# An mLSTM, a gated MLP and a top-1 MoE on one core: the first chunk's order on DVE, PE and ACT

## What was changed

Five edits, all in what runs before and during the first chunk.

- DVE's prologue: the two scans come right after the memsets. `pair_is` follows them, `odd_head` comes after the last step of the maxima, `half_of` after the copy of the first k.
- PE's idle products: 10 instead of 9 at the start, 2 instead of 1 after the first transposes.
- The copy of x's last 64 columns in chunk 0 is ACT's (`last_third`) for both batches, for batch 0 behind the copies of batch 1's q and k, for batch 1 behind those of batch 0's chunk 1 and ahead of `projected(0)`. In the other chunks it stays on DVE.
- DVE subtracts w_in's block 1 not before `weigh_scores(1)` but after it and after `x_low(0)`, right ahead of block 2.
- PE does `contribute(1)` of chunk 0 ahead of `project_in(0)` instead of behind the next scores.

```diff
--- before.py
+++ after.py
@@ -279,6 +279,7 @@
         tmp_ok, x1_ok, x_sb, eo_sb, sg1_ok, sg_ok = (
             sem2(n) for n in ("tmp_ok", "x1_ok", "x_sb", "eo_sb", "sg1_ok", "sg_ok"))
         num_ok, den_ok = sem("num_ok"), sem("den_ok")
+        DENS = 4
         xt_ps, xt_sb, xt_lo, v_ps, v_sb, bn_ok = (
             sem2(n) for n in ("xt_ps", "xt_sb", "xt_lo", "v_ps", "v_sb", "bn_ok"))
         u_ps, u_sb = sem("u_ps"), sem("u_sb")
@@ -819,6 +820,10 @@
                 past(act, v_ps[b], c)
                 A.activation(xth[:, :, b, :], PS[4 * b + 1][:, 0:XW].rearrange("p (k t) -> p k t", k=KD),
                              ACT.Copy).then_inc(xt_sb[b], 1)
+
+            def last_third(b):
+                act.wait_ge(den_ok, DENS * (b + 1))
+                A.activation(xb[b][:, DM:XW], xb[b][:, 2 * P:DM], ACT.Copy).then_inc(x_sb[b], 1)
 
             def projected(b, c):
                 act.wait_ge(v_ps[b], c + 1)
@@ -870,6 +875,8 @@
                         decay(0, c + 1, 0)
                         decay(0, c + 1, 1)
                     projected_both(c - 1)
+                if c == 0:
+                    last_third(0)
                 x_turned(0, c)
                 if c == 0:
                     gate_exp(1, 0)
@@ -881,6 +888,8 @@
                     decay(0, 1, 1)
                 if c < NC - 1:
                     turned(0, c + 1)
+                    if c == 0:
+                        last_third(1)
                     projected(0, c)
                     if 1 <= c <= KD:
                         turned_wo(c - 1)
@@ -1057,21 +1066,13 @@
             link(V.memset(busy, 1.0))
             link(V.memset(ones, 1.0))
             link(V.memset(ends_[:, :, :, 0:1], NEG))
-            by_pair = identf[0:NCH, 0:NCH].rearrange("p (j r) -> p j r", r=2)
-            dve.wait_ge(c_id, 1)
-            link(V.tensor_reduce(pair_is, by_pair, AXX, ALU.add))
-            dve.wait_ge(c_exp, 1)
-            link(V.tensor_reduce(odd_head, by_pair.rearrange("p j r -> p r j"), AXX, ALU.add))
-            link(V.tensor_copy(half_of.rearrange("p (r t) -> p r t", r=2), odd_head.unsqueeze(2).to_broadcast([NCH, 2, 64])))
-
-
             dve.wait_ge(d_fi, GATES_IN)
             link(V.tensor_tensor_scan(floc, ones, fgate, 0.0, ALU.mult, ALU.add))
             link(V.tensor_tensor(arow, igate, floc, ALU.subtract))
             V.tensor_tensor_scan(amax, arow, arow, NEG, ALU.max, ALU.max).then_inc(rows_ok, 1)
-            dve.wait_ge(rows_ok, ROW_LOCAL)
-
-
+            by_pair = identf[0:NCH, 0:NCH].rearrange("p (j r) -> p j r", r=2)
+            dve.wait_ge(c_id, 1)
+            link(V.tensor_reduce(pair_is, by_pair, AXX, ALU.add))
             dve.wait_ge(g_t, G_ENDS)
             link(V.tensor_copy(ends_[:, :, :, 1:NC], PS[5][0:1, 0:2 * P].rearrange("p (k x) -> p k x", k=2)
                                [:, :, 0:(NC - 1) * BH].rearrange("p k (c h) -> p k h c", h=BH)))
@@ -1086,8 +1087,11 @@
             V.tensor_scalar(nend, mrow[:, P - 1:P], -1.0, None, ALU.mult).then_inc(rows_ok, 1)
 
 
+            dve.wait_ge(c_exp, 1)
+            link(V.tensor_reduce(odd_head, by_pair.rearrange("p j r -> p r j"), AXX, ALU.add))
             dve.wait_ge(k_ps[0], 1)
             V.tensor_copy(kt[0], PS[1]).then_inc(k_sb[0], 1)
+            link(V.tensor_copy(half_of.rearrange("p (r t) -> p r t", r=2), odd_head.unsqueeze(2).to_broadcast([NCH, 2, 64])))
 
             def opened(b, c):
 
@@ -1102,8 +1106,6 @@
                     weight = ep_of[b][:, g_, :, :]
                     V.tensor_tensor(weight, PS[4 * b + g_].rearrange("p (j t) -> p j t", t=P), weight,
                                     ALU.mult).then_inc(p_sb[b], 1)
-
-            DENS = 4
 
             def output(b, c):
                 dve.wait_ge(pv_ps[b], c + 1)
@@ -1132,8 +1134,9 @@
                 past(dve, xt_ps[b], c)
                 V.tensor_tensor(by_head(xb[b][:, 0:DM]), by_head(tmp)[:, :, 0:D],
                                 rden[b].unsqueeze(2).to_broadcast([P, H, D]), ALU.mult).then_inc(den_ok, 1)
-                dve.wait_ge(den_ok, DENS * (2 * c + b) + 4)
-                V.tensor_copy(xb[b][:, DM:XW], xb[b][:, 2 * P:DM]).then_inc(x_sb[b], 1)
+                if c > 0:
+                    dve.wait_ge(den_ok, DENS * (2 * c + b) + 4)
+                    V.tensor_copy(xb[b][:, DM:XW], xb[b][:, 2 * P:DM]).then_inc(x_sb[b], 1)
 
             def contribution(b, c):
 
@@ -1167,14 +1170,13 @@
                 output(0, c)
                 if c < NC - 1:
                     contribution(0, c)
-                if c == 0:
-                    dve.wait_ge(split_hi, 2)
-                    V.tensor_tensor(wil[:, 1, :], wi[:, 1, :], wih[:, 1, :].bitcast(fp32), ALU.subtract).then_inc(split_lo, 1)
                 weigh_scores(1, c)
                 if c > 0:
                     statistics(1, c - 1)
                 if c == 0:
                     x_low(0, c)
+                    dve.wait_ge(split_hi, 2)
+                    V.tensor_tensor(wil[:, 1, :], wi[:, 1, :], wih[:, 1, :].bitcast(fp32), ALU.subtract).then_inc(split_lo, 1)
                     dve.wait_ge(split_hi, KD)
                     low = wih[REM:P, KD - 1, :]
                     V.tensor_tensor(low, wi[REM:P, KD - 1, :], low.bitcast(fp32), ALU.subtract).then_inc(split_lo, 1)
@@ -1644,7 +1646,7 @@
             unit = identf.bitcast(bf16)
 
             pe.wait_ge(rv, 1)
-            warm(9, busy)
+            warm(10, busy)
             pe.wait_ge(c_id, 1)
             pe.wait_ge(rows_ok, ROW_LOCAL)
             last_c = (NC - 1) * BH
@@ -1652,7 +1654,7 @@
                 last = T.transpose(PS[5][0:1, k_ * P:k_ * P + last_c], t[0:last_c, P - 1:P], identf[0:last_c, 0:last_c])
             last.then_inc(g_t, 1)
             T.transpose(PS[4][:, 0:NCH], arow, identf[0:NCH, 0:NCH]).then_inc(g_t, 1)
-            warm(1, busy)
+            warm(2, busy)
             pe.wait_ge(rows_ok, ROW_CARRY)
             T.transpose(PS[5][0:NCH, 2 * P:2 * P + 1], carry_c, identf[0:1, 0:1]).then_inc(g_t, 1)
             pe.wait_ge(c_id, ID_PADS)
@@ -1692,12 +1694,15 @@
                 values(1, c)
                 if c < NC - 1:
                     turn_qk(0, c + 1)
+                if c == 0:
+                    contribute(1, c)
                 project_in(0, c)
                 if 1 <= c <= KD:
                     turn_wo(c - 1)
                 if c < NC - 1:
                     scores(0, c + 1)
-                    contribute(1, c)
+                    if c > 0:
+                        contribute(1, c)
                     if c == 0:
                         warm(2, unit)
                     turn_x1(1, c)
```

## The program it belongs to

```python
# mLSTM, B=2, H=8, S=768, D=40: gates i, f per position; C and n are the state
for t in range(S):
    m_new = maximum(f[t] + m, i[t])
    C = exp(f[t] + m - m_new) * C + exp(i[t] - m_new) * outer(v[t], k[t])
    n = exp(f[t] + m - m_new) * n + exp(i[t] - m_new) * k[t]
    y[t] = sigmoid(o[t]) * (C @ q[t]) / maximum(abs(n @ q[t]), 1)
# gated MLP, 320 -> 1024: h = relu(x @ w_in); u, v = halves of h
#   v normalised over its features, mixed over positions by w_spatial, + b_spatial
#   x2 = (u * v_s) @ w_out
# MoE: per position one of 8 experts (argmax of x2 @ w_gate, or the last one taken
#   if sigmoid(x2 @ w_local) >= 0.5); out = p[e] * (relu(x2 @ w1[e]) @ w2[e])
```

## Baseline

| | |
|---|---|
| median of 3 runs | 385.27 us (384.97 to 385.48) |
| the profiled execution: its own time, and its span from first to last instruction | 384.72 us, 383.0 us |
| PE busy | 361.5 us, 94% of the span |
| DVE, ACT, POOL busy | 286.0, 208.3, 193.7 us |
| chain that ended last, shares | PE 83%, DVE 8%, waits for nothing seen 3%, ACT 2% |
| mean granted clock of PE | 0.98 |

### Its profile

One profiled execution on the slowest core, in us unless ns is written; L12 is line 12 of the kernel. 1 busy time (PEld: TensorE's weight loads), 2 busy tenths in 40 slices (PEclk: granted clock), 3 DMA queues, 4 the chain that ended last, 5 costly groups with the idle time before them and its releaser, 6 DMA issues.

```text
span 383.0 us, 8025 instructions
## 1 busy us (share of the span) xinstructions
PE 361.5 (94%) x2407; PEld 310.4 (81%) x2407; DVE 286.0 (75%) x537; ACT 208.3 (54%) x454; POOL 193.7 (51%) x220
## 2 busy tenths in 40 slices
PE   7989999999999999999999987899999999999952
PEld 3968999999999899999998734678887888888842
DVE  4599786887887899353467684988889999998940
ACT  2775564564545561224021524777788778878820
...
GB/s 121 230 174 144 142 155 179 122 168 99 192 83 116 0 257 128 22 0 76 263 387 140 302 159 146 288 372 124 94 75 76 82 64 56 82 38 38 40 6 8
DMA packets 71490, 50.27 MB, mean 131 GB/s; under 512 B 52682, under 2 KB 63211, under 8 KB 71452
## 3 DMA queue, kind: packets, MB, share of 16 engines
...
...
## 4 chain that ended last, share of the span: by engine, by line
PE 83%; DVE 8%; issue 3%; ACT 2%; DMA 1%; POOL 1%; ACTq 1%; DVEq 1%; POOLq 0%
PE psum L1929 14%; PE psum L1729 13%; PE psum L1894 11%; PE psum L1612 6%; PE psum L1601 6%; PE psum L1809 5%; PE psum L1565 5%; PE psum L1906 4%; PE psum L1914 3%; PE psum L1555 3%; PE psum L1577 2%; PE psum L1584 2%; PE psum L1533 1%; PE psum L1526 1%; PE psum L1875 1%
## 5 line engine op out<-in xcount | busy, mean ns | idle before, releaser
L724 POOL TENSOR_TENSOR late<-w1m,late 128x512 fp32r<-128x512 f32 x47 | 65.0, 1398 | 20.9 <-ACT late L991 20.3
L1454 DVE TENSOR_TENSOR late<-arena,late 128x640 fp32r<-128x640 f32 x60 | 60.0, 1020 | 10.6 <-issue 5.0
L1929 PE MATMUL psum<-late,xt_high_low 128*128 128x320 f32 x300 | 56.6, 322 | 1.9 <-DVE xt_high_low L1449 1.5
L1729 PE MATMUL psum<-halves 128*128 128x384 f32 x288 | 54.5, 340 | 0.0
L991 ACT ACTIVATE late<-w1m 128x512 fp32r x62 | 38.9, 632 | 26.5 <-PE psum L1894 19.5
L1894 PE MATMUL psum<-late 128*128 128x512 f32 x180 | 50.1, 409 | 2.4 <-ACT late L981 1.2
L1929 PEld LDWEIGHTS psum<-late,xt_high_low 128*128 128x128 f32 x300 | 47.8, 195 | 2.5 <-DVE xt_high_low L1449 1.9
L1729 PEld LDWEIGHTS psum<-halves 128*128 128x128 f32 x288 | 49.4, 188 | 0.1
L1002 ACT ACTIVATE late<-arena 128x640 fp32r x60 | 44.2, 740 | 7.2 <-PE psum L1929 2.0
L1894 PEld LDWEIGHTS psum<-late 128*128 128x128 f32 x180 | 31.0, 188 | 11.2 <-POOL late L724 4.0
L578 POOL TENSOR_SCALAR early<-early 128x320 f32<-128x320 f32 x12 | 12.1, 1012 | 35.7 <-ACT early L814 35.7
...
## 6 DMA issues: line engine op xcount, KB each, us to landing
...
w1m<-in_moe_w_dram SPq DMA_DIRECT2D x8, 1024.0 KB, 10.3
...
arena<-in_moe_w_spatial_dram ACTq DMA_DIRECT2D x6, 384.0 KB, 3.8
...
```

The source lines that it names most:

```text
L724: g.tensor_tensor(w1l[k % 2], w1m[:, ds(e * 2 * FF + k % 2 * FF + k // 2 * 512, 512)], w1h[k % 2].bitcast(fp32), ALU.subtract).then_inc(m_ ...
L1454: V.tensor_tensor(w2l[:, i * QW:(i + 1) * QW], w2s[:, ds(e * NFT * DM + i * QW, QW)], w2h[:, i * QW:(i + 1) * QW].bitcast(fp32), ALU.subtr ...
L1729: last = T.matmul(PS[n % 4][:, 0:HALF], v_[s_][:, dt * P:(dt + 1) * P], w_[half][:, s_ * HALF:(s_ + 1) * HALF], start=s_ == 0 and i == 0, ...
L1929: last = T.matmul(PS[5][:, 0:DM], h_[m // 4][:, m % 4 * P:(m % 4 + 1) * P], w_[:, m * DM:(m + 1) * DM], start=m == 0 and h_ is hsh and w_ ...
```

## Forecast, written ahead of the run

From 33 us on the kernel was taken as a queue of PE work. Scans 0.6, early clock 1.4 and order 0.7 sum to 2.7 us earlier, from 385.27 to 382.6 us; range 381.4 to 384.6.

## Timing with the edit

Change in run time: -0.57%.

The changed kernel takes 382.95 us (median of 17 runs, 381.10 to 386.30 but for one of 882.91), the kernel before 385.40 us in the same series (17 runs, 383.65 to 387.81). The ratio on record is 0.9943, 95% interval 0.9920 to 0.9966 (the two medians divide to 0.9936): faster by 0.6%. The forecast was 382.6 us. The profiled execution of the changed kernel took 381.16 us with a span of 379.4, against 384.72 and 383.0 before, so the two profiled executions lie 3.6 us apart and the medians 2.45.

The account below looks back on a forecast made before the run.

Parts of the forecast that it names:

- PE's event: Start of PE's first products of chunk 1, batch 0 (L1565), where gains are counted: 33.26 us before, 30.6 forecast.
- Scans first: DVE's prologue: the scan starts when both gates have landed, 4.1 instead of 4.72 us, 0.6 us earlier (bounds 0 to 1.2).
- The clock at the start: PE's start: two more idle products bring 2.4 GHz before 7.3 us; 1.4 us gained by batch 1's scores.
- w_in landing at 14.2: ACT's conversions of w_in wait for its load, so batch 1's scores start no earlier than about 18.5 us.
- the clock rises as late as before: Rival at PE's start: gap not quite closed, only 1.3 us gained, event at 32.0, 384.0 us; chance 25%.
- The x copy and the weighing: Chunk 0: batch 1's weighing starts at once, 19.8 instead of 23.07 us; values at 20.4; ACT's copy takes 0.25.
- w_in's low part: DVE's two subtractions in chunk 0, slowed beside POOL, done at 25.8 us (bounds 23.9 and 26.8; before 26.79).
- full alternation: DVE's two subtractions and POOL's instructions taking turns by the port rule, so the low part is done at 25.8 us.
- The row of L1172 alone: DVE's two subtractions priced at 1.21 and 1.08 us without hindrance from POOL, done at 23.9 us.
- Contribution ahead: PE in chunk 0: 1.05 us of contribution fills the wait before the projection, ends at 25.7, costs nothing.
- To the event: DVE bounds: 3.9 us from low part to weighing at 29.7, then ACT's copies; event at 30.6, PE idle 0.8.
- The second rival: Low clock follows PE's new 0.8 us idle after the projection: 1.7 of 2.7 us lost, 384.3 us; chance 12%.

Follow-up runs that it names:

- e3: The kernel before with only the new order of the first chunk, old start (late scans, 9 and 1 idle products); 384.44 us, ratio 0.9979.
- e11: The kernel before with only the scans first, 9 and 1 idle products and the old order; 384.51 us, ratio 0.9974.
- e1: The changed kernel with 9 and 1 idle products again instead of 10 and 2; 382.97 us, ratio 0.9940.
- e4: The changed kernel with the subtraction for w_in's block 1 back ahead of batch 1's weighing; 383.03 us, ratio 0.9954.
- e2: The kernel before with the new start alone (scans first, 10 and 2 idle products), old order; 383.39 us, ratio 0.9963.
- e10: The kernel before with only 10 and 2 idle products instead of 9 and 1, late scans, old order; 384.17 us, ratio 0.9968.
- e5: The changed kernel with batch 1's contribution back behind the next scores; 385.96 us, ratio 0.9992.
- e7: e4 without the two idle products ahead of batch 1's scores; 384.89 us, ratio 0.9948.
- e9: e4 with ACT's gate exponential and w_in's last high part ahead of x's high part; 383.54 us, ratio 0.9945.

## Afterwards

### Why the prediction was right

Forecast and range held: 382.95 us for 382.6. What held of the mechanism is its frame: the start delivers PE's event earlier, the distance behind it stays, and no low clock stood between the event and 363 us in the profiled execution. That the median came out so near is partly luck, since two misses cancel: the event came 0.9 us earlier than the sum had it, and the median gained 1.1 us less than the profiled pair. Point by point, by the prediction's numbers:

1. **Scans first.** Taken at 4.1, measured 4.03: the gate loads set it, as the bracket of the row says.
2. **The clock at the start.** "I take it that the rise comes before 7.3 us": 5.42. From the first transposes of q to the scores of batch 0 it is 3.17 us (6.96 to 10.13); the working had 3.1. The scores of batch 1 were to end at 19.8 and ended at 19.4. The bound behind that, w_in landing at 14.2, did not hold, since w_in's issue follows the start: it moved from 6.69 to 5.83 us, w_in landed 6.9 us later and its conversion (L843) began at 13.65. The wait of 0.57 us for q, which the working did not have, took part of that back. The rival that the clock rises as late as before (scans early, event at 32.0) was not met by any run; the nearest are e3, with late scans and the new order (32.03), and e11, with the rise at 10.32 and the old order (31.69). Not borne out is the reason given, that the idle products close the gaps and so bring the rise: it came at 6.33 without the two products (e1), and in six of the nine executions with them before the tenth began. The working also left out that the early scans close most of the first gap by themselves (0.22 us left in e1), and the second gap did not close at all: 0.60 us ahead of L1659, where it had been 0.54.
3. **The x copy and the weighing.** 19.50 for 19.8, ACT's copy 0.26 for 0.25, values of batch 1 at 20.34 for 20.4.
4. **w_in's low part.** This is the term of the sum that was mis-sized: done at 24.84, not 25.8. DVE and POOL do hinder each other: 1.47 and 1.95 us, where e4 has 1.24 with POOL idle and 1.22 where DVE started first. But the two together lost 1.0 us and not the 1.9 that full alternation with POOL's L579 and L585 would have cost. The row of L1172 alone gave 23.9, full alternation 25.8; the truth lies halfway. The Trainium skill, "SBUF — State Buffer", on the shared port pair, has a blocked instruction wait for the whole of the other. The rows agree for the second subtraction, which ends 1.09 us after POOL's L585 (23.75), and the other way round for L585, which ends about 0.9 us after the subtraction that was under way, here and in e4. They do not agree for the first: L1179 starts 0.06 after L579 and loses only 0.2 to 0.3 while L579 still has 0.95 to run. L579 has one input and L585 two.
5. **Contribution ahead.** It was to end at 25.7 and cost nothing; POOL's keys came at 23.8 and it held the projection back by 0.14 us, which starts at 24.98. e4 shows the other side of it, as named.
6. **To the event.** From the low part to L1107 it took 3.86 us (taken 3.9), from there to the event 0.95 (0.9). PE idled 0.30 us ahead of L1593, not 0.8. So the whole of the event's 0.95 us of advance on the forecast (29.65 for 30.6) is item 4's.

**The sum** put 0.6 to the scans, 1.4 to the clock at the start and 0.7 to the order. The division does not hold, since parts that overlap don't add: the whole start moves the event by 3.6 us in an execution in which no low clock follows the idle time (e2), half of it by 2.2 (e10) and 1.6 (e11) in executions in which one does, and the order alone by 1.2 (e3), all of it the low clock. So the order is worth something in these profiles only where it goes with a low clock that stays away, not because DVE's work is sooner done.

**The median.** The event moved 0.9 us further than forecast, and the median only 2.45 us. The missing 1.1 us are in the executions: the profiled one of the changed kernel lies 1.8 us below its median, that before 0.7 below its own (385.40). The second rival, the low clock that moves instead of going, got 12%; its place was wrong (L1593 idles 0.30 us and nothing follows), its price was right (1.7 against 1.5 and 1.6 measured), and such falls do occur later, in e5, e7 and e9. Six of the changed kernel's sixteen executions have a mean clock as low as theirs, which may be the same thing and isn't shown to be. The prediction had taken "no 0.50 before 300 us" from one execution for all of them.
